# Moving twelve late weight splits on GpSimd, and cutting the key preparation on VectorE in two

## What was changed

It does two things. In the first round GpSimd made two late low halves after each of the pieces 16 to 21. Now it makes all twelve between pieces 23 and 24, and each waits for a product of the same round: low half k for gate product k/2 where k is even, for value product (k-1)/2 where it is odd. In every round but the last, `close` and `prepare` stood right behind `route_ids`, ahead of a product. Now `close` with the first part of `prepare` stands behind the `p_low` of one pair, and the second part behind the `p_low` of the next.

```diff
--- before.py
+++ after.py
@@ -755,16 +755,17 @@
 
             def one_round(i, follows, late):
                 gathered = not follows
+                assert not late or split_at[STREAMED] < ids_at
                 for n in range(RING, STREAMED + RING if follows else STREAMED):
                     if not gathered and split_at[n] > ids_at:
                         pool.wait_ge(h_done, EVACUATED * (i + 1))
                         gather(i + 1)
                         gathered = True
+                    if n == STREAMED:
+                        for k in late:
+                            pool.wait_ge(val_done if k % 2 else gate_done, k // 2 + 1)
+                            late_low(k)
                     piece_low(i, n)
-                    if n >= 2 * RING:
-                        for k in late[:2]:
-                            late_low(k)
-                        late = late[2:]
                 if not gathered:
                     pool.wait_ge(h_done, EVACUATED * (i + 1))
                     gather(i + 1)
@@ -881,6 +882,10 @@
                                             ALU.is_ge).then_inc(route_ready if half else half_compared, 1)
 
             def prepare():
+                prepare_keys()
+                prepare_digits()
+
+            def prepare_keys():
 
                 link(nc.vector.reduce_max(best[:, :], over_experts(masked[:, :, :]), AX_X))
                 count_only(nc.vector.tensor_scalar(bits[:, :], best[:, :], 0.0, None, ALU.add))
@@ -890,6 +895,9 @@
                                                    ALU.arith_shift_right, ALU.bitwise_or))
                 link(nc.vector.tensor_tensor(wide[:, :, :], wide[:, :, :], per_expert(priority[:, :]), ALU.mult))
                 count_only(nc.vector.tensor_tensor(key[:, :], key[:, :], bits[:, :].bitcast(I32), ALU.bitwise_xor))
+
+            def prepare_digits():
+
                 link(nc.vector.reduce_max(top[:, 0, :], over_experts(wide[:, :, :]), AX_X))
                 count_only(nc.vector.tensor_tensor(digit_i[:, :, :], key[:, :].unsqueeze(1).to_broadcast([P, DIGITS, U]),
                                                    shift[:, :].unsqueeze(2).to_broadcast([P, DIGITS, U]), ALU.logical_shift_right))
@@ -1041,8 +1049,16 @@
                         vis[0] += 1
                     if vis[0] == VISITS and visit_at[VISITS - 1] <= at:
                         route_ids(i + 1)
+                        vis[0] += 1
+
+                def prepare_next():
+
+                    if vis[0] == VISITS + 1 and follows:
                         close()
-                        prepare()
+                        prepare_keys()
+                        vis[0] += 1
+                    elif vis[0] == VISITS + 2 and follows:
+                        prepare_digits()
                         vis[0] += 1
 
                 if follows:
@@ -1058,7 +1074,8 @@
                     product(i, f)
                     route_until(val_end[f] + us(0.4))
                     p_low(i, f)
-                assert vis[0] == VISITS + 1
+                    prepare_next()
+                assert vis[0] == VISITS + (3 if follows else 1)
                 if follows:
                     assert link_count[0] == ROUTE_CHAIN
                     for a in range(KD):
```

## The computation

```python
x = attn_out.transpose(0, 2, 1, 3).reshape(B * S, H * D)     # 3072 tokens x 512
logits = x @ w_gate                                          # 8 experts, 384 places each
order = np.argsort(-logits.flatten())                        # greedy: best pair first
for idx in order:
    tok, e = divmod(int(idx), E)
    if assigned[tok] >= 0 or counts[e] >= cap: continue
    assigned[tok] = e; counts[e] += 1
for e in range(E):
    mask = assigned == e
    out[mask] = np.maximum(x[mask] @ w1[e], 0.0) @ w2[e]
gate = 1 / (1 + np.exp(-(out @ moe2_w_gate)))                # 512 -> 1536
val = out @ moe2_w_val
return (gate * val) @ moe2_w_out                             # 1536 -> 512
```

## Where the time went without the edit

| | |
|---|---|
| time, median of 3 runs | 1139.66 us (1139.4 to 1141.39) |
| profiled execution, its own time | 1140.66 us |
| its span | 1138.9 us |
| PE busy | 1066.7 us (94%) |
| DVE busy | 564.3 us (50%) |
| ACT busy | 344.2 us (30%) |
| POOL busy | 371.1 us (33%) |

### One profiled run, no edit

One profiled execution on the slowest core, in us unless ns is written; L12 is line 12 of the kernel. 1 busy time (PEld: TensorE's weight loads), 2 busy tenths in 40 slices (PEclk: granted clock), 3 DMA queues, 4 the chain that ended last, 5 costly groups with the idle time before them and its releaser, 6 DMA issues.

```text
span 1138.9 us, 20418 instructions
## 1 busy us (share of the span) xinstructions
PE 1066.7 (94%) x7592; PEld 973.4 (85%) x7592; DVE 564.3 (50%) x1431; ACT 344.2 (30%) x659; POOL 371.1 (33%) x363
## 2 busy tenths in 40 slices
PE   5999933989999999999999999999999999999996
PEld 4888812878999989989998899989998999899995
DVE  3555458566355644564456535653556345631111
ACT  2444323322233223322341234123422232224211
POOL 5444301571244123503250325041504151325101
PEclk9999955999999999999999999999999999999998
DMA  9999443311132113212231223121312130304000
GB/s 209 237 243 231 111 120 102 112 38 47 56 103 74 47 56 93 83 39 64 81 96 37 66 66 111 37 66 56 114 31 69 54 113 19 93 23 144 19 1 28
DMA packets 172960, 96.47 MB, mean 85 GB/s; under 512 B 80224, under 2 KB 158048, under 8 KB 172896
## 3 DMA queue, kind: packets, MB, share of 16 engines
q1 hardware_dynamic: 169056, 82.92, 27.6%
q0 software_dynamic: 3840, 12.59, 3.4%
HBM read 82.90 MB, written 12.58 MB: 84 GB/s over the span
## 4 chain that ended last, share of the span: by engine, by line
PE 75%; DVE 8%; issue 2%; POOL 0%; ACT 0%; DMA 0%; DVEq 0%; POOLq 0%
PE bank L1143 19%; PE bank L1145 18%; PE bank L1144 18%; PE bank L1221 6%; PE bank L1222 5%; PE bank L1223 5%; DVE above L879 2%; PE bank L1138 1%; DVE prefix L919 1%; PE bank L1102 1%; PE bank L1110 1%; DVE best L885 0%; DVE top L893 0%; PE bank L1129 0%; ACT ph L811 0%
## 5 line engine op out<-in xcount | busy, mean ns | idle before, releaser
L741 POOL TENSOR_TENSOR ring<-ring_raw,ring 128x512 fp32r<-128x512 f32 x184 | 239.0, 1304 | 432.5 <-ACT ring L791 429.2
L1143 PE MATMUL bank<-h2h,resident 128*128 128x384 f32 x768 | 263.2, 343 | 0.7 <-DVE h2l L1009 0.2
L1145 PE MATMUL bank<-h2h,resident 128*128 128x384 f32 x768 | 258.0, 336 | 0.0
L1144 PE MATMUL bank<-h2l,resident 128*128 128x384 f32 x768 | 257.5, 335 | 0.0
L1143 PEld LDWEIGHTS bank<-h2h,resident 128*128 128x128 f32 x768 | 144.4, 188 | 4.7 <-DVE h2l L1009 1.3
L1144 PEld LDWEIGHTS bank<-h2l,resident 128*128 128x128 f32 x768 | 144.4, 188 | 3.1
L1145 PEld LDWEIGHTS bank<-h2h,resident 128*128 128x128 f32 x768 | 144.1, 188 | 0.0
L791 ACT ACTIVATE ring<-ring_raw 128x512 fp32r<-128x512 f32 x192 | 117.6, 623 | 68.1 <-DMA ring_raw<-in_moe_w_out_dram 43.0
L1018 DVE TENSOR_TENSOR pf<-bank,gate 128x384 f32<-128x384 f32 x96 | 53.1, 554 | 169.4 <-PE bank L1145 165.7
L811 ACT ACTIVATE ph<-pf 128x384 fp32r<-128x384 f32 x96 | 50.4, 525 | 243.0 <-DVE pf L1018 243.0
L807 ACT ACTIVATE gate<-bank 128x384 f32<-128x384 f32 x96 | 47.1, 491 | 214.5 <-PE bank L1145 214.5
(11 more groups left out here) (174 smaller groups left out, 1739.4 us busy)
## 6 DMA issues: line engine op xcount, KB each, us to landing
ring_raw<-in_moe_w_dram SPq DMA_DIRECT2D x128, 256.0 KB, 2.9
ring_raw<-in_moe_w_out_dram SPq DMA_DIRECT2D x64, 256.0 KB, 2.9
qraw<-in_q_dram SPq DMA_DIRECT2D x24, 256.0 KB, 4.4
kraw<-in_k_dram SPq DMA_DIRECT2D x24, 256.0 KB, 4.9
vraw<-in_v_dram SPq DMA_DIRECT2D x24, 256.0 KB, 5.1
xrows<-xrow SPq DMA_DIRECT2D x24, 256.0 KB, 3.2
resident_raw<-in_moe_w_gate_dram SPq DMA_DIRECT2D x12, 256.0 KB, 4.5
resident_raw<-in_moe_w_val_dram SPq DMA_DIRECT2D x12, 256.0 KB, 4.8
```

What stands on the lines that cost most here:

```text
L741: nc.gpsimd.tensor_tensor(ring[:, s, 1, :], ring_raw[s][:, :], ring[:, s, 0, :].bitcast(F32), ALU.subtract).then_inc(piece_lo, 1)
L1143: nc.tensor.matmul(ps, wh, xhi, start=start, stop=False)
L1144: nc.tensor.matmul(ps, wh, xlo, start=False, stop=False)
L1145: return nc.tensor.matmul(ps, wl, xhi, start=False, stop=stop)
```

## Timing with the edit

The edit saved 1.1% of the run time.

| | median | range |
|---|---|---|
| before | 1140.53 us | 1139.4 to 1142.04 |
| after | 1128.14 us | 1127.87 to 1128.93 |

The ratio is 0.9892 (95% interval 0.9875 to 0.9909): 12.4 us faster, where 8.9 us was forecast.

The account below looks back on a forecast made before the run. TensorE was taken as the bound, through its idle time and clock. 4.96 + 1.5 + 3.7 - 1.3 = 8.9 us was to come off 1139.66 us, giving 1130.8 us, range 1128.5 to 1135.5 us.

Parts of the forecast that it names:

- the price of a wait: TensorE's waits for comparisons and for pl, each counted at its idle gap in the trace: 4.96 us and 3.7 us.
- The waits for `pl`: Seven TensorE waits, because close and prepare stand ahead of a product; moving these was to return 3.7 us.
- The idle time of round one: TensorE waiting for comparisons held up by GpSimd's late splits; moving the splits away was to return about 4.96 us.
- a collision of 1.3 us with the last digit comparison: In round one, a moved late split likely meets the last comparison, giving back 1.3 us, the longest wait's size.
- The clock: Behind round one's idle stretch, granted clock 0.89 over 14 us; if the drop goes too, 1.5 us comes back.
- The later visits have gaps wide enough: Behind the digit comparisons, moved late splits were to cost nothing beyond one likely collision of 1.3 us.
- The feared loss: Ten moved splits behind the digits each stop TensorE 1.3 us: 13 us lost against 10.2 gained, 1142.5 us; slower 0.03.
- Split and put behind `p_low`: Close and prepare, cut in parts, each fit into the time of a pair, so 3.7 us of waits goes.

## Looking back

### Why the prediction of direction and mechanism was right, and its size too small

The main cause is shown. While GpSimd ran a weight split (the making of a low half), VectorE operations with two tensor inputs in SBUF were held: a digit comparison took 1.6 us in place of 0.55 us. TensorE waited 4.7 us for them in round one, and then ran 3.4 us at half clock. With the comparison's ladder, the table it compares against, read from PSUM, and the splits left in their old place, the comparisons took 0.55 us beside the same GpSimd work, round one fell from 124.5 to 117.9 us, and the median of the kernel from 1141.9 us (where TensorE only waited for both halves of a comparison, which that edit needs) to 1134.6 us; three of its ten executions still took over 1142 us, which stays open. Moving the late splits alone gave 1133.4 us against 1140.8 us. The other part is independent: with `close` and `prepare` (VectorE's preparation of the next choice of tokens) alone moved behind the low half of a product, the kernel took 1136.1 us. The gains add: 7.4 + 4.7 us, against 12.5 us for both on that chip.

The step that failed is the price of a wait. The forecast of 8.9 us took the idle gap that the trace names as what a wait of TensorE costs, for the comparisons and for `pl`, the low half of a product. Matmuls here overlap their neighbours by half: each takes 0.34 us and starts 0.18 us behind the last. A wait ends that overlap too: a gap of 0.41 us was 0.74 us from start to start, where 0.18 us is usual, and the next start came 0.08 us late.

Term by term:

- **The waits for `pl`, put at 3.7 us, the sum of the gaps.** They cost 5.3 us in the profiles of the two kernels, and 4.7 us by the medians with this part of the change alone. Rounds two to seven, which have six of the seven waits, became 4.7 us shorter in all, and the wait in round one held 0.65 us. From start to start the seven held 4.8 us more than the same places after the change; the rest is the slower start behind each.
- **The idle time of round one, put at 4.96 us, less a collision of 1.3 us with the last digit comparison.** The kind and the place were right, the net of 3.66 us was too small. The matmul behind the last of these waits comes 4.95 us earlier in the round after the change. The gaps ahead of it shrank by 4.2 us, from 4.9 to 0.7 us; the other 0.7 us is again mostly lost overlap. The collision itself was one wait with a gap of 0.71 us. With the late splits made to wait for products two tiles further on it vanished, and the kernel took 1127.5 us against 1128.5 us on one chip.
- **The clock, put at 1.5 us.** Nearly right. The fall to half speed, 1.2 in place of 2.4 GHz, came behind the waits and is gone with them; the matmuls in it took 1.6 us longer than after the change. Two more profiles of the kernel before had 3.4 us and 6.8 us at half speed in round one, so this term changes from one execution to the next.
- **"The later visits have gaps wide enough", by which no other step of the choice of tokens would hold TensorE up.** Right for the spread splits only. With all twelve back to back, the step behind the digit comparisons came 2.0 us late and the kernel took 1132.1 us. The feared loss, ten splits that each stop TensorE for 1.3 us, didn't happen: in the changed kernel not one of the later steps did.
- **"Split and put behind `p_low`".** The place was needed, the cut wasn't: with the whole preparation behind one `p_low` the time was 1128.5 us, although the next product came 2.1 us late.

Of the missing 3.5 us (12.4 measured, 8.9 forecast), 1.6 us is the price of the waits for `pl`, 1.3 us that of the waits for the comparisons, net of the collision, and 0.1 us the clock. The remaining 0.5 us isn't settled; the median of the kernel before alone moved by more, from 1139.66 us with three executions to 1140.53 us with four. From 1139.66 us, where the forecast started, the terms as measured (5.3 + 4.95 + 1.6 us) lead to 1127.8 us, where 1128.14 us was measured. The 0.8 us ahead of round one in the first pair of profiles isn't part of this: in the next profile of the changed kernel round one began at 195.2 us, as before. The range, from 1128.5 us, was too narrow at its lower end because its terms were taken at the gaps that the trace names.

### What to carry to other kernels

Where GpSimd works beside VectorE, look at what each VectorE operation reads: those with two tensors in SBUF, and some with one, are held while a GpSimd operation runs (a comparison took 1.6 in place of 0.55 us beside splits of 1.3 us), and in a chain of small ones beside back-to-back splits each link lost 0.7 to 1.1 us. Either spread the GpSimd work over times in which VectorE's chain has slack, or read one operand from PSUM. And price a wait of TensorE by the distance from matmul start to matmul start, not by the idle gap, which leaves out the lost overlap.

### What the hardware showed that I had not expected

- The hold isn't fully exclusive at its edges. Beside back-to-back splits in the kernel before, two comparisons took 3.12 us together, and the second, 1.61 us long, started 1.51 us behind the first: that is the time for one comparison and one split. Undisturbed, two comparisons take 1.03 us, so the second starts 0.48 us behind the first, and two splits take 2.54 us and start 1.26 us apart: 1.74 us for one of each. So about 0.2 us of each pair overlaps. The Trainium skill, SBUF — State Buffer, section "Who interferes with whom", says the loser "fully blocks"; by these rows it does, but for that overlap.
- The half clock doesn't follow from the sum of idle time. With TensorE waiting for both halves of a comparison, round one had 7.3 us idle (117.24 of 124.52 us busy) in three waits of 1.8 to 3.1 us, and its granted clock rounds to 1.00, with no fall behind them. With the splits back to back it had 2.7 us idle and one fall, behind a wait of 2.0 us; the kernel before had one fall in each of three profiles, with 5.4 to 5.9 us idle in waits of up to 1.5 us, and the version with `close` and `prepare` alone moved had two, with 5.1 us idle. What decides it stays open.
